# Attention without loops on the engines, and its product with v with the transposed probabilities as the stationary operand

**Profile.** One profiled execution on the slowest core, in us unless ns is written; L12 is line 12 of the kernel. 1 busy time (PEld: TensorE's weight loads), 2 busy tenths in 40 slices (PEclk: granted clock), 3 DMA queues, 4 the chain that ended last, 5 costly groups with the idle time before them and its releaser, 6 DMA issues.

```text
span 1151.3 us, 20766 instructions
## 1 busy us (share of the span) xinstructions
PE 1018.1 (88%) x5815; PEld 796.5 (69%) x5816; DVE 479.7 (42%) x1271; ACT 329.0 (29%) x862; POOL 340.7 (30%) x514
## 2 busy tenths in 40 slices
PE   3888888888730599999999999799999999999998
PEld 2556566565520488888888887598888888888887
DVE  3666666666443444454454454452212112121111
ACT  1655565655502313222232000451111111111110
POOL 2645354453206645654564000442001000000000
PEclk9999999999955699999999999799999999999999
DMA  5233435334707745554553133501002001100000
GB/s 135 70 98 91 122 67 124 91 97 119 255 2 270 230 147 158 162 162 135 161 172 110 38 132 124 174 1 56 1 1 74 1 1 43 31 1 1 37 1 36
DMA packets 112665, 107.32 MB, mean 93 GB/s; under 512 B 63134, under 2 KB 73670, under 8 KB 112622
## 3 DMA queue, kind: packets, MB, share of 16 engines
q1 hardware_dynamic: 91278, 63.39, 18.7%
q10 hardware_dynamic: 18432, 33.56, 9.7%
q0 software_dynamic: 2912, 9.81, 2.6%
HBM read 77.97 MB, written 23.52 MB: 88 GB/s over the span
## 4 chain that ended last, share of the span: by engine, by line
PE 64%; POOL 2%; DMA 1%; DVE 1%; issue 1%; ACT 0%; POOLq 0%
PE ps_hm L1386 18%; PE ps_ym L1402 13%; PE ps_h L1084 12%; PE ps_y L1099 12%; PE ps_z L1402 4%; PE ps_t L1120 2%; PE ps_z L1105 2%; POOL xs_dram L796 2%; PE ps_x L1068 1%; PE ps_ut L1372 1%; DMA xs_dram<-x_rows,slot_tok 0%; PE ps_u L1363 0%; DMA xs<-xs_dram 0%; DMA x<-ys_dram,slot_flat 0%; DVE x L1268 0%
## 5 line engine op out<-in xcount | busy, mean ns | idle before, releaser
L1286 DVE SCALAR_TENSOR_TENSOR hT_lo<-ps_hm,hT_hi 128x512 fp32r<-128x512 f32 (+1 forms) x80 | 51.1, 638 | 254.5 <-ACT hT_hi L1341 254.5
L1341 ACT ACTIVATE hT_hi<-ps_hm 128x512 fp32r<-128x512 f32 (+1 forms) x80 | 44.4, 556 | 300.1 <-PE ps_hm L1386 300.0
L232 POOL TENSOR_SCALAR bias<-cum_bc,cum_i 128x128 f32<-128x128 f32 (+4 forms) x160 | 91.8, 574 | 120.3 <-DMA cum_bc<-cum_dram 119.5
L1386 PE MATMUL ps_hm<-uT_hi,wa_hi 128*128 128x512 f32 (+1 forms) x320 | 120.8, 377 | 1.4 <-DVE uT_lo L1260 1.4
L1386 PE MATMUL ps_hm<-uT_hi,wa_lo 128*128 128x512 f32 (+1 forms) x320 | 119.9, 375 | 0.0
L1386 PE MATMUL ps_hm<-uT_lo,wa_hi 128*128 128x512 f32 (+1 forms) x320 | 119.7, 374 | 0.0
L259 ACT ACTIVATE probs<-probs,negmax 128x128 f32<-128x128 f32 (+4 forms) x160 | 95.4, 599 | 42.9 <-DVE negmax L330 21.6
L1208 POOL DMA_INDIRECT x<-ys_dram,slot_flat x18 | 17.1, 949 | 294.8 <-DMA out_y<-x 186.1
L330 DVE CUSTOM_DVE_ANT_0 probs<-bias,ps_s 128x128 f32<-128x128 f32 (+4 forms) x160 | 80.4, 525 | 43.8 <-PE ps_s L475 20.4
L1084 PE MATMUL ps_h<-xwa_hi,xT_hi 128*128 x200 | 90.8, 454 | 4.3 <-issue 2.7
L897 POOL TENSOR_TENSOR xwa_lo<-xw_raw,xwa_hi 128x512 fp32r<-128x512 f32 x56 | 71.4, 1290 | 57.2 <-ACT xwa_hi L938 57.0
(11 more groups left out here) (192 smaller groups left out, 1894.2 us busy)
## 6 DMA issues: line engine op xcount, KB each, us to landing
xw_raw<-in_w ACTq DMA_DIRECT2D x128, 256.0 KB, 3.2
cum_bc<-cum_dram SPq DMA_DIRECT2D x32, 288.0 KB, 3.9
xs_dram<-zero SPq DMA_DIRECT2D x1, 6900.0 KB, 22.9
xs<-xs_dram SPq DMA_DIRECT2D x25, 276.0 KB, 4.2
ys_dram<-ys SPq DMA_DIRECT2D x25, 256.0 KB, 2.4
x_rows<-x_pair SPq DMA_DIRECT2D x16, 320.0 KB, 4.4
out_y<-x SPq DMA_DIRECT2D x18, 256.0 KB, 2.1
q_raw<-in_q SPq DMA_DIRECT2D x32, 128.0 KB, 3.4
```

The lines of the kernel that those rows point to most:

```text
L232: nc.gpsimd.tensor_scalar(bias[h][0:r, DOFF[t]:DOFF[t] + w], cum_bc[n][0:r, h, 0:w], -1.0, cum_i[n][0:r, t, h:h + 1], ALU.mult, ALU.add).t ...
L1286: nc.vector.scalar_tensor_tensor(hT_lo[g % RING][:, 0:w], ps_h[g % 2][:, 0:w], 0.0, hT_hi[g % RING][:, 0:w], ALU.max, ALU.subtract).then_i ...
L1341: nc.scalar.activation(hT_hi[g % RING][:, 0:w], ps_h[g % 2][:, 0:w], ACT.Relu).then_inc(h_hi_done, 1)
L1386: ins = nc.tensor.matmul(ps_h[g % 2][:, 0:w], wp[:, c, P * m:P * (m + 1)], up[:, c, 0:w], start=(j == 0), stop=(j == len(products) - 1))
```

**Timings so far.**

| | before |
| --- | --- |
| median of three runs | 1153.39 us |
| the profiled execution: its own time | 1153.15 us |
| the profiled execution: span | 1151.3 us |
| granted TensorE clock, mean of the span | 0.959 |
| TensorE matmul busy | 1018.1 us (88%) |
| VectorE, ScalarE, GpSimd busy | 479.7, 329.0, 340.7 us |
| attention's loop | up to about 304 us of the span |
| start of the last tile's transposition in two neighbouring pairs | 150.36 and 168.43 us, 18.07 us apart |

**Task.**

```python
scores = scale * np.matmul(q, k.transpose(0, 1, 3, 2))      # 4 batches, 8 heads, 576 rows, 64 columns, fp32
cum = np.cumsum(np.maximum(s, 0.0), axis=-1)
bias = -(cum[:, :, :, None] - cum[:, :, None, :])
scores = np.where(causal, -1000000000.0, scores + np.minimum(bias, 0.0))
scores = scores - np.max(scores, axis=-1, keepdims=True)
attn = np.exp(scores)
attn = attn / (np.sum(attn, axis=-1, keepdims=True) + 1e-09)
return np.matmul(attn, v).astype(np.float32)
```

**Patch.** The product with v takes the transposed probabilities as the stationary operand and v (64 columns of one head) as the moving one, head after head. The rows come out in place, VectorE normalises them from there, and `oT`, its copy on ScalarE and its transposition on TensorE go. The five loops are written out: Python loops in place of the engines' loops, so that buffer and DRAM addresses and the values that semaphores are compared with are constants. The increments of the semaphore `passed`, before most waits, go as well. The function for the gate logits is unchanged in the source; its slice of `wg` becomes a constant.

```diff
@@ -103,7 +103,6 @@
     pT = [[sb(f"pT{n}_{h}", [P, BANK]) for h in range(2)] for n in range(2)]
     x_pair = [sb(f"x_pair{n}", [P, NT, P]) for n in range(2)]
     xT = sb("xT", [P, SEQ])
-    oT = sb("oT", [P, P])
     negmax = sb("negmax", [P, 2, NT, 2])
     first_min = sb("first_min", [P, 2])
...
                 if before is not None:
                     sp.wait_ge(bias_done, SLOTS * (before + 1))
                 for h in range(2):
-                    sp.dma_start(cum_bc[n][:, h, :], cum_dram[bass.ds(2 * i + h, 1), :].to_broadcast([P, SEQ])).then_inc(cb_in[n], 16)
+                    sp.dma_start(cum_bc[n][:, h, :], cum_dram[2 * i + h:2 * i + h + 1, :].to_broadcast([P, SEQ])).then_inc(cb_in[n], 16)
 
             def store_pair(i, n):
 
                 sp.wait_ge(normed, NT * (i + 1))
-                sp.dma_start(x_rows[:, i // PPB, :, bass.ds((i % PPB) * P, P)], x_pair[n][:, :, :]).then_inc(x_out[n], 16)
+                sp.dma_start(x_rows[:, i // PPB, :, P * (i % PPB):P * (i % PPB + 1)], x_pair[n][:, :, :]).then_inc(x_out[n], 16)
 
             sp.dma_start(s_rows[:, :], s.rearrange("b h s -> (b h) s")).then_inc(s_in, 16)
             sp.dma_start(wg[:, :], w_gates).then_inc(wg_in, 16)
...
@@ -201,7 +198,7 @@
             for i in range(2, 4):
                 load_pair(i, i % 2, before=i - 2)
                 store_pair(i - 2, i % 2)
-            with sp.Fori(0, (PAIRS - 4) // 2) as ii:
+            for ii in range((PAIRS - 4) // 2):
...
@@ -228,11 +225,9 @@
                         r, w = ROWS[t], KEYS[t]
                         if later(i):
                             pool.wait_ge(biased, SLOTS * (i - 1) + 2 * t + h + 1)
-                        pool.sem_inc(passed, 1)
                         nc.gpsimd.tensor_scalar(bias[h][0:r, DOFF[t]:DOFF[t] + w], cum_bc[n][0:r, h, 0:w], -1.0,
                                                 cum_i[n][0:r, t, h:h + 1], ALU.mult, ALU.add).then_inc(pool_step, 1)
                         pool.wait_ge(pool_step, SLOTS * i + 2 * t + h + 1)
-                        pool.sem_inc(passed, 1)
                         diag = bias[h][0:r, DOFF[t] + 128 * t:DOFF[t] + w]
                         nc.gpsimd.affine_select(out=diag, in_=diag, pattern=[[-1, r]], compare_op=ALU.is_ge, fill=masked,
                                                 base=0, channel_multiplier=1).then_inc(bias_done, 1)
...
+                if g >= 2:
                     act.wait_ge(pv_done, g - 1)
                 src, dst = ps_pT[h], pT[(par + t) % 2][h]
                 if t < NT - 1:
@@ -273,20 +268,8 @@
                     nc.scalar.copy(dst[:, 0:w], src[:, 0:w])
                     nc.scalar.copy(dst[0:LAST, w:w + LAST], src[0:LAST, w:w + LAST]).then_inc(pT_done, 1)
 
-            def evict_output(i, t):
-
-                g = NT * i + t
-                act.wait_ge(pv_done, g + 1)
-                if not isinstance(g, int) or g >= 1:
-                    act.wait_ge(o_ps, g)
-                nc.scalar.copy(oT[:, 0:ROWS[t]], ps_o[:, 0:ROWS[t]]).then_inc(oT_done, 1)
-
             def pair(i, par):
                 for t in range(NT):
-                    if t >= V_LAG:
-                        evict_output(i, t - V_LAG)
-                    elif later(i):
-                        evict_output(i - 1, t - V_LAG + NT)
                     def exps():
                         for h in range(2):
                             exp(i, par, t, h)
@@ -302,12 +285,11 @@
                         exps()
 
             pair(0, 0)
-            with act.Fori(0, (PAIRS - 2) // 2) as ii:
+            for ii in range((PAIRS - 2) // 2):
                 pair(2 * ii + 1, 1)
                 pair(2 * ii + 2, 0)
             pair(PAIRS - 1, 1)
             for t in range(NT - V_LAG, NT):
-                evict_output(PAIRS - 1, t)
                 if t + V_LAG - T_LAG < NT:
                     for h in range(2):
                         evict(PAIRS - 1, 1, t + V_LAG - T_LAG, h)
...
@@ -352,11 +332,11 @@
                 dve.wait_ge(norm_link, 2 * g + 1)
                 nc.vector.reciprocal(rsum[:, t, :], rsum[:, t, :]).then_inc(norm_link, 1)
                 dve.wait_ge(norm_link, 2 * g + 2)
-                dve.wait_ge(o_ps, g + 1)
+                dve.wait_ge(pv_done, g + 1)
                 if t == 0 and later(u):
                     dve.wait_ge(x_out[par], 16 * u)
                 nc.vector.tensor_tensor(x_pair[par][0:r, t, :].rearrange("p (h d) -> p h d", h=2),
-                                        ps_o[0:r, P:2 * P].rearrange("p (h d) -> p h d", h=2),
+                                        ps_o[0:r, 0:P].rearrange("p (h d) -> p h d", h=2),
                                         rsum[0:r, t, :].unsqueeze(2).to_broadcast([r, 2, HD]), ALU.mult).then_inc(normed, 1)
 
             def qk_evict(use, par, step):
...
@@ -467,9 +445,8 @@
 
                 g = NT * i + t
                 r, w = ROWS[t], min(KEYS[t], BANK)
-                if not isinstance(g, int) or g >= 2:
+                if g >= 2:
                     pe.wait_ge(biased, 2 * (g - 1))
-                pe.sem_inc(passed, 1)
                 half = [slice(HD * h, HD * (h + 1)) for h in range(2)]
...
@@ -495,21 +471,15 @@
                 r = ROWS[t]
                 if t == 0:
                     pe.wait_ge(v_in[par], 48 * (u + 1))
-                if not isinstance(g, int) or g >= 1:
+                if g >= 1:
                     pe.wait_ge(normed, g)
                 pe.wait_ge(pT_done, 2 * g + 2)
-                pe.sem_inc(passed, 1)
-                for j in range(t + 1):
-                    kr = ROWS[j]
-                    for h in range(2):
-                        ins = nc.tensor.matmul(ps_o[HD * h:HD * (h + 1), 0:r], v_raw[par][0:kr, j, HD * h:HD * (h + 1)],
-                                               pT[(par + t) % 2][h][0:kr, j * r:(j + 1) * r], start=(j == 0), stop=(j == t))
+                for h in range(2):
+                    for j in range(t + 1):
+                        kr = ROWS[j]
+                        ins = nc.tensor.matmul(ps_o[0:r, HD * h:HD * (h + 1)], pT[(par + t) % 2][h][0:kr, j * r:(j + 1) * r],
+                                               v_raw[par][0:kr, j, HD * h:HD * (h + 1)], start=(j == 0), stop=(j == t))
                 ins.then_inc(pv_done, 1)
-
-            def output_rows(i, t):
-                pe.wait_ge(oT_done, NT * i + t + 1)
-                pe.sem_inc(passed, 1)
-                nc.tensor.transpose(ps_o[0:ROWS[t], P:2 * P], oT[:, 0:ROWS[t]], ident[:, :]).then_inc(o_ps, 1)
 
             def qk_transposes(use, par, u, step):
 
...
@@ -569,10 +537,6 @@
                         transpose_probs(i, t - T_LAG)
                     elif later(i):
                         transpose_probs(i - 1, t - T_LAG + NT)
-                    if t >= V_LAG:
-                        output_rows(i, t - V_LAG)
-                    elif later(i):
-                        output_rows(i - 1, t - V_LAG + NT)
...
@@ -589,7 +553,7 @@
             for step in range(3):
                 qk_transposes(step, 0, 0, step)
             pair(0, 0, 0)
-            with pe.Fori(0, (PAIRS - 2) // 2) as ii:
+            for ii in range((PAIRS - 2) // 2):
```

More of the change, by code:

```diff
@@ L142, in attention @@
     pv_done = sem("pv_done")
-    oT_done, o_ps = sem("oT_done"), sem("o_ps")
     normed = sem("normed")
@@ L150, in attention @@
     tail_first = sem("tail_first")
-    passed = sem("passed")
     norm_link = sem("norm_link")
@@ L246, in _ @@
                 nc.gpsimd.tensor_copy(x_rows[0:LAST, b, NT - 1, UCOL:UCOL + RANK], u_rows[0:LAST, NT - 1, :])
-            with pool.Fori(0, (PAIRS - 2) // 2) as ii:
+            for ii in range((PAIRS - 2) // 2):
                 biases(2 * ii + 1, 1, ii)
@@ L325, in bias_tile @@
                     dve.wait_ge(pT_ps, k - SLOTS + 1)
-                dve.sem_inc(passed, 1)
                 acc = negmax[0:r, par, t, h:h + 1]
@@ L438, in _ @@
             pair(0, 0, 0)
-            with dve.Fori(0, (PAIRS - 2) // 2) as ii:
+            for ii in range((PAIRS - 2) // 2):
                 pair(2 * ii + 1, 1, ii)
@@ L600, in _ @@
                     transpose_probs(PAIRS - 1, t + V_LAG - T_LAG)
-                output_rows(PAIRS - 1, t)
             x_transposes(PAIRS - 1, 1)
```

**Forecast.** TensorE was taken to set the pace, busy 17.20 of 20 us. Per pair of heads -1.0 + 0.7 - 0.6 - 0.3 = -1.2 us, times about 15 pairs = -18 us, gave 1135 us, range 1116 to 1152.

**After the run.** Change in run time: +2.9%.

The changed kernel took 1184.44 us (median of four runs, 1180.62 to 1195.52) against 1153.34 us before: a ratio of 1.0286 (95% interval 1.0255 to 1.0316), 2.9% slower. The profiled execution took 1180.62 us, its span is 1178.7 us, the mean granted clock 0.94. The last transposition of probabilities starts at 340.0 us, before it was 311.1 us: the whole loss lies in the attention.

The account below looks back on a forecast made before the run.

Parts of the forecast that it names:

- At full clock a pair was to become 1.2 us shorter: Attention, per pair of heads: the sum of all terms, -1.2 us, times about 15 pairs = -18 us.
- The clock was taken as given: Attention: TensorE's times were read from a 20 us stretch at full clock and used for every pair.
- The product was to cost 0.7 us more of a pair: Product with v: forty records gain 7 ns, the last tile's twenty about 22 ns: +0.3 and +0.4 us.
- The output's transposition was to give back 1.0 us: Output's transposition on TensorE: 78 matmuls go, estimated at 0.2 us each when pipelined, saving 1.0 us per pair.
- Fixed addresses were to halve the logits products, 0.6 us: Small logits products: fixed addresses replace register slices, ten go from about 120 to 60 ns each, saving 0.6 us.
- Increments and hand-offs were to give 0.3 us: Attention, per pair: removed semaphore increments and shorter hand-offs save 0.3 us.
- The case for slower, 1177 us: Product with v: if a 128-by-128 weight load sets the pitch, 2.8 us more, about 1177 us; chance 0.13.

**Why the prediction was wrong.**

Forecast was 1135 us and faster; measured was 1184.44 us, 31 us slower than the 1153.34 of before. The main cause of the loss is TensorE's granted clock. In the attention of the changed kernel it fell from 1.00 (2.4 GHz) to 0.50 (1.2 GHz) in 7 of 14 pairs of heads, four times for 10.2 us and three times for 3.4 us. The fourteen pairs grew by 27.6 us in all: the seven undisturbed ones have become 0.36 us longer each, and the seven with a fall stand another 22.6 us above those, 15.5 us of it in the four pairs with the long falls. In the other three TensorE had also waited 1.0 to 1.6 us for the load of k, so not all of the rest is the clock. A run with the same weight loads and the same hand-offs, in which the full tiles streamed 128 columns of v in place of 64 and left half of the output unread, kept the clock at 0.99 and took 1163.5 us: 21 us come back when the clock does. The 10 us that stay are for the most part longer pairs at full clock (18.8 us, 18.1 before); the rest lies in two pairs in which the clock still fell for 3.4 us.

The forecast missed by more than the clock. At full clock a pair was to become 1.2 us shorter and became 0.36 us longer, which is 23 us over 15 pairs; the pairs with a fall are the other 23. Either alone would have put the time past 1152 us, the upper end of the range.

Step by step:

- *The clock was taken as given.* The prediction priced everything at full clock, because the stretch it was read from showed 1.00. This step failed. What TensorE did before the long falls: the logits products, ten loads, eight of them of 128 columns, for 9 streamed each, and then the turned product, loads of 128 columns for 64 streamed, without a wait in between. With the same loads in the product, 32 streamed columns gave 1207 to 1220 us and a mean clock of the span of 0.899 to 0.912, the change's 64 gave 0.925 to 0.940, and 128 gave 0.958 or more. So more work did not bring the clock down and less did not save it. The Trainium skill, "TensorE: Matmul & The Clock Gate", Part 1, says that the default state is throttled and that activity releases the throttle; the direction agrees with these three runs. The busy time of the profile does not tell the clock: it was 246.14 of 260 us at a mean clock of 0.92 and 245.51 us at 0.99.
- *The product was to cost 0.7 us more of a pair.* This term was mis-sized: it cost 3.2, for forty records went from 55 to 113 ns and the last tile's twenty from 36 to 79. The row taken as the nearest, a transposition with 128 columns loaded and 64 streamed at 62 ns, loads 64 rows; the row kept for the slower case, 128 rows by 128 columns at 110 ns, was the right one. That the load sets the spacing of the full tiles is shown: they stand 113 ns apart with 64 columns streamed and 117 with 128, and the logits products 112 ns with 9. Loaded in halves of 64 columns that take turns on the two halves of the array, twice as many records stand 30 ns apart, and the kernel takes 1156.26 us (ratio 1.0023, 0.9995 to 1.0051). The Trainium skill, "TensorE: Matmul & The Clock Gate", section "LDWEIGHTS (loading the stationary operand)", puts a load at its columns over 1.2, by estimate 107 ns for 128, near the 113 measured. The same section of the Trainium skill says that the row count does not matter. Here that agrees with the load's own record (138 ns with 64 rows, 141 with 128), but not with the spacing of 62 ns with 64 rows.
- *The output's transposition was to give back 1.0 us.* By difference it gave about 1.5: TensorE's busy time of a pair at full clock rose by 1.7 us (15.85 to 17.55) although the product took 3.2 more.
- *Fixed addresses were to halve the logits products, 0.6 us.* No row stood behind the 60 ns assumed for them. They gave nothing: ten records still take 1.27 us, 112 ns each.
- *Increments and hand-offs were to give 0.3 us,* also without a row. The straight-line code alone (loops written out, increments gone) shortened an undisturbed pair by 0.6 us (18.1 to 17.5), mostly through fewer idle gaps on TensorE. The kernel gained nothing from it (1153.44 us, ratio 0.9996): the shorter pair runs into the load of k, for which TensorE waited 19.7 us in place of 2.6, and at five of these waits the clock fell for 3.4 us. Together with the turned product it is worth 20 us: the product alone, in loops, took 1204.05 us.
- *The case for slower, 1177 us,* named the right load and put the product at 2.8 us more, near the 3.2 measured. But it reckoned with pairs 1.5 us longer, and undisturbed ones grew by 0.36: the turned product alone, in loops, made a pair at full clock about 1 us longer (to 19.0), because a part of it filled idle time, and the straight-line code took 0.6 off again. That 1177 lies near the 1184.44 measured is luck: most of the loss came through the clock, which this case did not have either.

Left open: why some pairs of the changed kernel keep the clock and others, with the same work, lose it.

**What to carry to other kernels.**

Before turning a product round, compare columns loaded with columns streamed: a load of 128 rows by 128 columns cost about 113 ns here whether 9, 64 or 128 columns followed, so short streams pay for the load, while half-width products that take turns on the two halves of the array cost 30 ns each. Read the clock column beside the busy share wherever a change shortens streams: here TensorE counted as busy for 2.00 of 2 us while its clock was 0.50. And when one change has two parts, run each alone: here the straight-line code was worth nothing by itself, the turned product cost 50 us by itself, and together they cost 31.

**What the hardware showed that was not expected.**

- A matmul that streamed columns nobody reads made the kernel 21 us faster (1163.5 against 1184.44 us), by keeping the granted clock at 0.99 in place of 0.92. It helped only where the wider stream was free: with the last tile's product widened too, the clock was 0.98 and the time 1183.31 us.
- Products with 64 columns loaded that all used the same half of the array stood 79 ns apart with 64 columns streamed and 133 ns with 128, more than the 117 ns of a full 128-column load with 128 streamed; taking turns between the halves they stood 30 ns apart with 64 streamed. Products that take turns also add to another part of the output each time, and no run separates the two.
- In the straight-line kernel with the old product, five of TensorE's 13 waits for a load (1.57 to 2.69 us) came with a clock of 0.50 for 3.4 us, in which eight transpositions took 1.91 us in place of 1.04; other waits, of up to 1.90 us, left the clock at 1.00.
